# A fused attention and two-mixer kernel: later transfers, the global terms, and the order of VectorE and GpSimd work in the second mixer

**Profile.** One profiled execution on the slowest core, in us unless ns is written; L12 is line 12 of the kernel. 1 busy time (PEld: TensorE's weight loads), 2 busy tenths in 40 slices (PEclk: granted clock), 3 DMA queues, 4 the chain that ended last, 5 costly groups with the idle time before them and its releaser, 6 DMA issues.

```text
span 496.0 us, 8394 instructions
## 1 busy us (share of the span) xinstructions
PE 487.6 (98%) x2917; PEld 445.6 (90%) x2917; DVE 325.8 (66%) x797; ACT 192.3 (39%) x413; POOL 267.7 (54%) x315
## 2 busy tenths in 40 slices
PE   7999999999999999999999999999989999999997
PEld 5999999899999999889999998888878899888897
DVE  7998999569535433399625436798887665655552
ACT  6999898555112121146112214344232321321230
POOL 3575566599798983739798882554930310000040
PEclk9999999999999999999999999999989999999999
DMA  7897675522132232104242242133102211000002
GB/s 239 326 304 242 239 219 147 157 85 84 58 95 85 83 110 85 44 0 128 64 129 85 72 134 72 65 110 125 42 2 60 67 66 64 0 1 0 2 32 96
DMA packets 27083, 49.81 MB, mean 100 GB/s; under 512 B 3360, under 2 KB 17696, under 8 KB 27040
## 3 DMA queue, kind: packets, MB, share of 16 engines
q1 hardware_dynamic: 27040, 49.26, 31.6%
HBM read 39.81 MB, written 3.15 MB: 87 GB/s over the span
## 4 chain that ended last, share of the span: by engine, by line
PE 87%; DVE 11%; issue 1%; ACT 1%; DMA 1%; DVEq 0%
PE bank L323 63%; PE bank L1800 7%; PE bank L1506 5%; PE bank L1536 4%; PE bank L1539 4%; PE bank L1520 2%; PE bank L1518 2%; DVE act_raw L1224 2%; DVE zc L1240 1%; DVE zs L1258 1%; DVE act_raw L1218 1%; DVE za L1234 1%; DVE tile L1202 1%; DVE zb L1253 1%; DMA counts<-both_counts 1%
## 5 line engine op out<-in xcount | busy, mean ns | idle before, releaser
L323 PE MATMUL bank<-wsplit 128*128 128x256 f32 (+2 forms) x816 | 148.8, 338 | 0.0
L323 PEld LDWEIGHTS bank<-wsplit 128*128 128x128 f32 x816 | 134.1, 188 | 13.3
L710 POOL TENSOR_TENSOR wsplit<-wraw,wsplit 128x512 fp32r<-128x512 f32 (+1 forms) x77 | 102.1, 1327 | 41.4 <-ACT wsplit L883 25.5
L323 PE MATMUL bank<-wsplit,zs 128*128 128x512 f32 (+1 forms) x576 | 105.0, 342 | 2.1 <-DVE zs L1258 2.1
L323 PEld LDWEIGHTS bank<-wsplit,zs 128*128 128x128 f32 x576 | 90.9, 191 | 16.7 <-issue 2.5
L778 POOL TENSOR_TENSOR split<-act_raw,split 128x384 fp32r<-128x384 f32 x12 | 12.5, 1079 | 105.5 <-ACT split L1008 105.5
L652 POOL TENSOR_TENSOR wsplit<-qk_raw,wsplit 64x256 fp32r<-64x256 f32 x46 | 38.0, 827 | 33.1 <-DVE wsplit L1051 32.8
L323 PE MATMUL bank<-split,wsplit 128*128 128x384 f32 x276 | 53.8, 339 | 0.4 <-DVE zb L1235 0.3
L704 POOL CAST wsplit<-wraw 128x512 fp32r<-128x512 f32 (+1 forms) x59 | 36.1, 612 | 26.9 <-PE bank L323 17.5
L323 PEld LDWEIGHTS bank<-split,wsplit 128*128 128x128 f32 x276 | 47.3, 188 | 1.1 <-DVE zb L1235 0.5
L1371 DVE SCALAR_TENSOR_TENSOR wsplit<-bank,wsplit 128x384 fp32r<-128x384 f32 x30 | 16.7, 558 | 38.1 <-ACT wsplit L961 26.9
(11 more groups left out here) (126 smaller groups left out, 749.9 us busy)
## 6 DMA issues: line engine op xcount, KB each, us to landing
wraw<-weights SPq DMA_DIRECT2D x28, 512.0 KB, 3.4
qk_raw<-qk SPq DMA_DIRECT2D x23, 528.0 KB, 4.5
wraw<-weights SPq DMA_DIRECT2D x8, 768.0 KB, 4.1
vt<-v SPq DMA_DIRECT2D x10, 520.0 KB, 4.6
xT<-turned SPq DMA_DIRECT2D x64, 48.0 KB, 2.0
out<-act_raw SPq DMA_DIRECT2D x16, 192.0 KB, 1.9
xT<-turned_early SPq DMA_DIRECT2D x16, 96.0 KB, 2.7
xT<-wraw SPq DMA_DIRECT2D x32, 48.0 KB, 2.0
```

The source lines that it names most:

```text
L323: mm = pe.matmul(dst, lhs(a), rhs(c), start=first and i == 0, stop=last and i == 2, skip_group_check=True)
L710: ins = pool.tensor_tensor(dst[:, cols], src[:, cols], hi[:, cols].bitcast(F32), ALU.subtract)
```

**Timings so far.**

| what | value |
|---|---|
| median of three runs | 496.21 us (496.01 to 496.32) |
| the profiled execution, its own time | 497.82 us |
| its span in the profile | 496.0 us |
| mean granted TensorE clock | 0.996 of full speed |
| PE busy | 487.6 us (98%) |
| DVE busy | 325.8 us (66%) |
| ACT busy | 192.3 us (39%) |
| POOL busy | 267.7 us (54%) |
| DMA | 49.81 MB, mean 100 GB/s |

**Reference program.**

```python
# attention: q, k, v are (2, 8, 768, 64), n_global = 8, n_local = 96
scores = scale * q @ k.T;  keep = is_global | is_local
dist = where(is_global & ~is_local, n_local, abs(rel));  bias = -slope[head] * dist
a = softmax(where(keep, scores + bias, -1e9));  x = a @ v          # then (2, 768, 512)
# first mixer
h = relu(x.T @ w_tok1) @ w_tok2;  u = x + h.T
x = u + relu(u @ w_ch1) @ w_ch2
# second mixer
theta = x @ w_theta
y = w_tok_r @ (x * cos(theta)) + w_tok_i @ (x * sin(theta))        # over the 768 tokens
u = x + y;  out = u + relu(u @ w_ch)
```

**Modification.**

- `sp.wait_ge(qk_in[0][1], 16)`: the transfers of the second unit and everything behind them are issued once the second half of the first unit's heads has landed.
- `find_global_terms` and the first global bias move from VectorE to GpSimd, with one fused operation written as two. On VectorE `keys_lo(0, 1)` and `first_queries_lo(1)`, in this new order, stand ahead of the wait for that bias and ahead of `join_globals`.
- `WARM` goes from 13 to 11.
- `CHAN_FROM` goes from 3 to 6, and the second chunk waits for one more half instead of two more: the split of the two `w_ch` chunks waits for `z_used` 6 and 7 in place of 3 and 5.
- `finish_x2` for parts 3 to 7, before all behind `z_to_lo(2, 0)`, now stands between `find_angles` and `multiply_x`: parts 3 and 4 in tile 2, parts 5, 6 and 7 in tile 3.
- `z_to_lo(g, 0)` comes ahead of `tile_to_lo` of a later tile.

```diff
--- before.py
+++ after.py
@@ -42,7 +42,7 @@
 VD = D + 1
 HALF_H = H // 2
 WIN = 2 * P + G
-WARM = 13
+WARM = 11
 FILL = [2] * 6
 FILLED = 2 * len(FILL) + 2
 LATER = 6
@@ -71,7 +71,8 @@
 MIX_RAW_AT = RING1_AT + 2 * RING1
 TOKRI_AT = [4, 2, 3, 5, 8, 6]
 CHAN_AT = [7, 9]
-CHAN_FROM = 3
+CHAN_FROM = 6
+FINISH_IN = {2: (3, 4), 3: (5, 6, 7)}
 LAST_BANK = [[0, 1, 2, 3, 0, 1, 2, 3], [6, 7, 0, 1, 2, 3, 6, 7]]
 HALF = 1024
 QUAD = 32
@@ -579,6 +580,7 @@
                 heads = slice(2 * p, 2 * p + 2)
                 sp.dma_start(qk_raw[:, 0, heads], qk[0, 0, :, heads]).then_inc(pair_in[p], 16)
             load_queries_keys(0)
+            sp.wait_ge(qk_in[0][1], 16)
             for n in range(UNITS):
                 b, t = divmod(n, T)
                 if n + 1 < UNITS:
@@ -645,6 +647,21 @@
                 pool.memset(slopes[:, h:h + 1], SLOPES[h]).then_inc(slopes_ready, 1)
             link(pool.memset(half_pi[:, :], TWO_PI / 4))
 
+            def find_global_terms():
+                ng, nl = cf[:, 0:1], cf[:, 2:3]
+                pool.tensor_scalar(c_gkey, c_gkey, ng, None, ALU.is_lt)
+                link(pool.tensor_scalar(c_gkeep, c_grel, nl, None, ALU.is_ge))
+                link(pool.tensor_tensor(c_gkeep, c_gkeep, c_gkey, ALU.mult))
+                pool.tensor_scalar(c_gdrop, c_gkeep, -MASKED, MASKED, ALU.mult, ALU.add)
+                link(pool.tensor_scalar(c_gdist, c_gkeep, nl, -1.0 / SCALE, ALU.mult, ALU.mult))
+
+            def first_global_bias():
+                heads = c_gheads[:, 0:H * G].rearrange("p (h g) -> p h g", h=H)
+                link(pool.tensor_tensor(heads, c_gdist[:, 0:G].unsqueeze(1).to_broadcast([P, H, G]),
+                                        slopes[:, :].unsqueeze(2).to_broadcast([P, H, G]), ALU.mult))
+                pool.tensor_tensor(gbias[:, :, 0, :], heads, c_gdrop[:, 0:G].unsqueeze(1).to_broadcast([P, H, G]),
+                                   ALU.add).then_inc(gbias_ready, 1)
+
             def queries_lo(m):
                 n, p = divmod(m, PAIRS)
                 heads = slice(2 * p, 2 * p + 2)
@@ -655,6 +672,10 @@
 
             pool.wait_ge(ident_ready, 1)
             pool.wait_ge(slopes_ready, H)
+            pool.wait_ge(consts, 4)
+            pool.wait_ge(counts_ready, 1)
+            find_global_terms()
+            first_global_bias()
             for m in range(FIRST, PAIRS):
                 queries_lo(m)
 
@@ -760,7 +781,7 @@
                     elif chunk >= CHAN:
                         slot = CHAN_AT[chunk - CHAN]
                         pool.wait_ge(h2_done, B * BLOCKS)
-                        pool.wait_ge(z_used, CHAN_FROM + 2 * (chunk - CHAN))
+                        pool.wait_ge(z_used, CHAN_FROM + chunk - CHAN)
                     if chunk == THETA:
                         pool.wait_ge(h_ready, B * OUTB)
                     if TOKRI <= chunk < CHAN:
@@ -1073,13 +1094,6 @@
                                   rinv[:, q % 2].unsqueeze(2).to_broadcast([P, HALF_H, D]),
                                   ALU.mult).then_inc(x_done, 1)
 
-            def find_global_terms():
-                ng = cf[:, 0:1]
-                link(dve.tensor_scalar(c_gkey, c_gkey, ng, None, ALU.is_lt))
-                link(dve.scalar_tensor_tensor(c_gkeep, c_grel, nl, c_gkey, ALU.is_ge, ALU.mult))
-                dve.tensor_scalar(c_gdrop, c_gkeep, -MASKED, MASKED, ALU.mult, ALU.add)
-                link(dve.tensor_scalar(c_gdist, c_gkeep, nl, -1.0 / SCALE, ALU.mult, ALU.mult))
-
             def build_global_bias(t, count):
                 cols, width = slice(t * G, (t + count) * G), count * G
                 heads = c_gheads[:, 0:H * width].rearrange("p (h g) -> p h g", h=H)
@@ -1117,19 +1131,16 @@
             queries_hi(0, 0)
             first_queries_lo(0)
             keys_lo(0, 0)
-            find_global_terms()
-            dve.wait_ge(slopes_ready, H)
-            build_global_bias(0, 1)
             for m in range(STEPS):
                 n, p = divmod(m, PAIRS)
                 if m == 4 * PAIRS + 2:
                     flag = load_flag(dve)
                 if m == 0:
+                    keys_lo(0, 1)
+                    first_queries_lo(1)
                     dve.wait_ge(gbias_ready, 1)
                     dve.wait_ge(own_ready, 1)
                     join_globals(slice(0, HALF_H))
-                    first_queries_lo(1)
-                    keys_lo(0, 1)
                 if m == 1:
                     dve.wait_ge(bias_ready, H)
                 if m == PAIRS:
@@ -1152,6 +1163,7 @@
                     join_globals(slice(HALF_H, H))
                     find_base(slice(UNSEEN, P))
                 if m == PAIRS - 1:
+                    dve.wait_ge(gbias_ready, 1)
                     build_global_bias(1, 2)
                     dve.wait_ge(gbias_ready, 2)
                 after = n + 1
@@ -1428,14 +1440,12 @@
                     g = b * T + s
                     if g >= 2 and not (b and s == 0):
                         find_angles(g)
+                        for i in FINISH_IN.get(g, ()):
+                            finish_x2(B - 1, i)
                         multiply_x(g)
+                        z_to_lo(g, 0)
                     if g >= 2 and g + 2 < B * T:
                         tile_to_lo(B * T + g + 2)
-                    if g >= 2 and not (b and s == 0):
-                        z_to_lo(g, 0)
-                    if g == 2:
-                        for i in range(3, 2 * KD):
-                            finish_x2(B - 1, i)
                     if g and not (b and s == 0):
                         z_to_lo(g, 1)
                     if b == 0 and s >= T - 2:
```

**Effect.** Run time went down by 0.52%.

The kernel after takes 494.19 us, the median of eight executions (493.65 to 495.46), beside 496.32 us for eight executions of the kernel before, run alongside it. The ratio is 0.9948, with a 95% interval of 0.9932 to 0.9964. The change is faster by 0.5%, and the time lies at the upper edge of the forecast range (0.01 us inside it), 2.6 us above the likeliest case.

The account below looks back on a forecast made before the run. TensorE was taken to bound the kernel, the change helping only where it waits. 496.2 us less 3.8 us (wait 2.1, slow clock 1.7) and 0.8 us at the start gave 491.6 us, range 490.2 to 494.2 us.

Parts of the forecast that it names:

- the likeliest case: The predicted time of 491.6 us, from 496.2 - 3.8 - 0.8 us; chance 0.90 for faster by over 0.2%.
- The wait in the second mixer: Between 359 and 362 us TensorE idles 2.1 us for the low part of tile 3's first half; all 2.1 us go.
- GpSimd's split running beside VectorE: Split of the last weights from 354.0 us makes tile 3 late; begun near 359.5 us, low part some 4 us earlier.
- The slow clock: After the second mixer's wait, granted clock 0.57 for four microseconds costs about 1.7 us; it goes with the wait.
- The start: Second heads' low keys end near 7.1 us instead of 8.63 us; of about 1.5 us, 0.8 us counts.
- the other risk that the forecast named: At the start, the second unit's transfers are issued later, so its first keys may come late; 1 us in the slower case.
- The way to a slower time: Later split delays tile 5 by two to three microseconds; with slow clock and keys 1 us late, about 497.5 us; slower: 0.04.

**Why the direction was right and the gain under half of the forecast.**

The direction and the mechanism of the main gain were right: the kernel after is faster, its median 2.13 us lower, because TensorE no longer waits for tile 3 of the second mixer. The forecast was 491.6 us, a gain of 4.6 us, made of 2.1 us of waiting, 1.7 us of slow clock behind it, and 0.8 us at the start. The measured time is 494.19 us. The range went up to 494.2 us, and the time fell inside by 0.01 us, less than executions of one kernel at full clock differ (494.02 to 494.32 us, but for one at 493.65 us). That it fell inside was luck: the forecast's own sum without the slow clock is 493.3 us, and it gives no reason for the upper end of its range. In what follows the level of a kernel is the median of its executions at full clock (a mean granted clock of 0.999 or more), and a slowed execution is one with a mean clock below 0.9985.

**The wait in the second mixer: right, 2.0 us.** This is the main cause of the measured gain. Before, TensorE stood idle for 2.11 us until tile 3's low part came; after, it waits 0.31 us, for tile 5. With the mixer's part of the change alone, executions at full clock take 494.33 us against 496.33 us. The forecast counted 2.1 us and did not subtract the 0.3 us that tile 5 would wait.

**Why that wait went: right for the pair, not for the parts.** The forecast named GpSimd's split running beside VectorE. It does stretch VectorE: a product with x takes 1.78 us beside it and 0.68 us without it. The Trainium skill says so too ("GPSIMD Engine Reference", section "Specifications": GpSimd's interfaces to SBUF are shared with VectorE, with contention for VectorE's instructions that have two inputs in SBUF or run in a two-port mode), and for two inputs the trace agrees, 1.78 against 0.68 us. An operation with one input in SBUF was stretched as well, 1.40 us against 0.43 us; in which mode it ran, no trace here shows. Moving the split alone lowered the level by only 0.67 us. It brought tile 3's low part 2.3 us earlier, but then tile 4 kept TensorE waiting for 0.25 us and tile 5 for 1.20 us. Moving VectorE's additions for the second batch alone, the split left early, won 0.45 us and left a wait of 2.0 us, because beside the split they took 3.97 us instead of 1.36 us, far more than the 1.3 us in which VectorE waits for sine and cosine. Together they won 2.0 us. The later split makes the gap in VectorE's work quiet, and the additions in the gap make VectorE early enough to bear the split beside tile 4.

**The slow clock: the step that failed.** The forecast took 1.7 us off, from the four microseconds at a granted clock of 0.57 behind the wait. It took them off the median of 496.2 us, which did not contain them. The profiled execution took 497.82 us by its own time, with a mean clock of 0.996, and the median execution took 1.6 us less. Both numbers stood side by side before the change: a stretch seen in a profile whose own time is 1.6 us above the median is not part of that median. With the kernel before run again, seven of twelve executions had the full clock and a level of 496.36 us, and five had a mean clock of 0.996 or 0.997 and took 497.4 to 497.9 us. The profiled one of these had its slow stretch at 12 us, with none behind the wait of 2.1 us. So a slow stretch costs 1.3 to 1.5 us and comes in some executions only. The four profiles that caught one show it at two places: twice near the start, twice behind the long wait in the mixer. Seven executions of the kernel before had a mean clock of 0.993 and took about 499.1 us, twice the cost. That can be both places in one execution or one longer stretch: the one profile at 0.993, of another kernel, shows a single stretch of some six microseconds near the start.

**What the slow clock is worth all the same.** Over all kernels that leave TensorE idle for 2 us or more in the mixer, 58 of 120 executions were slowed; over all in which that stretch is at most 0.3 us or filled, 15 of 83. (The kernel with a wait of 1.2 us had 3 of 12.) With the kernel before and nine unused products put into TensorE's wait, the low part as late as ever, it was 1 of 12 against 12 of 25 of the kernel before run beside it. So the idle stretch does bring the slow clock in, in a part of the executions. In the mean of all executions, slowed or not, the kernel after run again took 494.35 us against 497.15 us, 2.8 us less, where the level is 2.24 us lower; for the mixer's part alone the mean is 2.5 us lower where the level is 2.0 us lower. The slow clock is thus worth about 0.5 us on average, a third of the 1.7 us forecast. In the comparison that was forecast it was worth nothing, since the median of the kernel before, 496.32 us, is its level. But close to half of that kernel's executions are slowed, and in three later sets of 24 to 35 executions its median lay at 496.5 to 497.2 us. A median so near the border moves with the draw. Why one execution is slowed after the same wait and another is not stays open; no run here tells it.

**The start: right in sign, half the size.** The forecast counted 0.8 us. The change at the start alone, without that in the mixer, lowered the level by 0.37 us, and the traces show attention ending 0.3 to 0.6 us earlier. The second heads' low keys end at 7.00 us, as forecast (7.1 us), but TensorE then needs the low part of their queries too, which ends at 7.45 us, so their scores start 0.9 us earlier and not 1.5 us. At the third heads' scores the lead is 0.6 to 0.7 us (9.63 and 9.71 us against 10.31 us): they wait for the low part of their queries, and VectorE rounds these only after it has waited 0.2 us for GpSimd's bias and joined it. Rounding them ahead of that wait brought the third scores to 9.15 us, but the fourth, bound by GpSimd in the same way, stayed at 11.44 us, and the level was no lower (494.25 us). The hold on the second unit's transfers, the other risk that the forecast named, makes ScalarE wait 0.7 to 0.9 us for the second unit's keys. Attention ended at 91.97 and 92.28 us with it and at 91.92 us without it, and the level is 494.05 us with it and 493.90 us without. So the hold brings nothing that these runs show in the level, and it costs attention 0.1 to 0.4 us. Whether it keeps the clock up stays open: 4 of 37 executions of the five kernels with the whole change and a hold, and 8 of 22 of the two without one, were slowed. What the two warming products fewer bring was not tested apart; before, the warming products kept TensorE busy until the first heads' scores began at 7.17 us, and after, these began at 6.32 us.

**The way to a slower time did not come.** It had GpSimd's later split make tile 5 late by 2 to 3 us, with a slow clock behind that, and the second unit's keys 1 us late. TensorE waits for tile 5, but for 0.3 us (1.2 us with the split moved alone), and the slow clock does not follow in the profile. The keys are taken up at 10.57 and 10.88 us, against 10.45 us before.

The sum of the measured terms is 2.0 us for the mixer and 0.4 us for the start, 2.4 us, against a level that is 2.24 us lower in the kernel after. Moving the first turns of columns into tile 5's gap takes the last wait away, at 493.64 us; with the third queries rounded earlier and a hold on the second pair only, the time is 493.14 us, the lowest of these runs.

**What to carry to other kernels.**

Before taking a cost out of a profile, put the profiled execution's own time beside the median: what makes up the difference is not in that median. What removing it is worth is its size times its chance, and that shows in the mean of many executions. Two edits on one chain can each bring little and together much, when one makes room that the other needs; price them together, and look for the next tile that becomes late. A transfer held back to favour an earlier one must be priced by when its own consumer asks for it.

**What the runs showed of the hardware.**

The same kernel on one core, with the same waits, has some executions at the full granted clock and some with a slow stretch. With the kernel before, the four microseconds behind the same 2.1 us of idle TensorE had a clock of 0.57 in one profile and 1.00 in the next. Stretches at 0.50 (1.2 of 2.4 GHz) near the start lasted some three microseconds in one profile and six in another; TensorE had been busy for 1.29 and for 0.91 of the 2 us from 8 to 10 us. That alone does not tell them: in the two profiles of the kernel after it was busy for 1.22 and 1.12 us there, and the clock stayed at 1.00. Nine unused products of 128x512 into a free bank took 2.23 us and went with fewer slowed executions, at no cost to the level. Beside GpSimd's split, VectorE's operations of 128x512 with two inputs in SBUF took up to 1.78 us instead of 0.68 us, and three additions 3.97 us instead of 1.36 us.
